# Two tiles shared by both batches, and a last tile of 384 columns in both layers

## The chip, the cores and the metric

The kernel runs on one core of one Trainium2 chip. The metric is the device time of one execution, in microseconds (us). The engines are called by their names and by the short forms of the profile: TensorE (PE, its weight loads PEld), VectorE (DVE), ScalarE (ACT), GpSimd (POOL) and SyncE (SP, which issues the DMAs here).

## The reference

The input x has 2 batches of 3008 rows and 256 columns. The reference takes a Fourier transform over the rows and one over the columns, keeps the real part, and sends the 6016 rows that result through two layers, each with a hidden width of 2048:

```python
X = np.fft.fft(x, axis=1)
X = np.fft.fft(X, axis=2)
x = X.real.astype(np.float32).reshape(B * S, D)
h = x @ w_in                                    # first layer, 256 -> 2048
g = np.where(h >= 1, h, np.where(h <= -1, 0.0, (h + 1) ** 2 / 4))
x = g @ w_out                                   # 2048 -> 256
h = x @ w_in2                                   # second layer
g = np.maximum(0.01 * h, h)
return g @ w_out2
```

## The kernel before

The transform over 3008 = 47 x 64 rows is done in two steps. The first step (`stage1`) multiplies by a 47-point transform whose columns are the residues k2, of which 0 to 23 are computed; it writes a DRAM scratch with one group of 128 rows for each batch and k2. The second step (`stage2`) multiplies by the 64-point transform with its twiddles. The mirrored rows, those of 47 - k2, are not transformed: they come out of the first layer as even part minus odd part, where the computed rows are even part plus odd part. For k2 = 0 there is no mirrored row to deliver.

From there on the work goes by 12 tiles. A tile holds four groups of 64 rows (`PAIRS` = 256 columns) and, behind them, the 256 mirrored columns, so a full tile has `ROWS` = 512 columns. Tiles 0 to 5 are of batch 0, tiles 6 to 11 of batch 1; tile 5 holds k2 = 0 to 3 of batch 0, tile 11 those of batch 1. In tile 5 all 512 columns are computed and the 64 mirrored ones of k2 = 0 are not stored. In tile 11 `cols2` cuts the second layer to 448 columns, and the first layer has 512.

Each tile goes through 16 units of 128 hidden values in each layer, so each layer has 192 units. Unit 176 is the first of tile 11. All products are made of three matmuls, since each operand is split into a high and a low half: high by high, high by low, low by high. One unit has four pieces on TensorE:

- `hidden1` (first layer, in): 6 matmuls of 256 columns
- `sum1` (first layer, out): 6 matmuls of as many columns as the tile has
- `hidden2` (second layer, in): 6 matmuls of `cols2` columns
- `sum2` (second layer, out): for each 128 rows of the tile 3 matmuls of 256 columns, so 12 in all. In tile 11 the fourth group has 64 rows, and still 3 matmuls of 256 columns. The rows stand as stationary operand, that is as the weights of the load.

The order is written out by hand. A slot g of each engine's program issues `hidden2` of unit g - 19, `sum1` of unit g - 3, `sum2` of unit g - 20 and `hidden1` of unit g. So the second layer runs one tile and three units behind the first, and behind the last unit of the first layer there is a stretch, called the drain here, in which only `hidden2` and `sum2` of tile 11 are left: `hidden2` of a unit, then `sum2` of the unit before it. In the drain `hidden2` alternates between two PSUM banks (p_h2, which the profile calls p_h, and p_eo).

Behind `hidden2` of a unit stands a chain over the other engines: ScalarE multiplies by 0.01 (`leaky`, L691), VectorE takes the maximum (L814), ScalarE rounds the high half (L698), and GpSimd subtracts it to get the low half (`split_g2`, L373). `sum2` needs the high half first and the low half for its last matmuls. Each engine works its instructions in the order of its program; waits are on semaphores that count finished units. At the end of a tile ScalarE and VectorE copy the result out of two PSUM banks into y_out (L714 and L841), and SyncE stores it (L309 and L314).

Of the kernel before, what the change touches and what calls it, by code (L numbers as in the profile page):

```python
# [39 lines left out]
def fft_mlp_mlp(nc, x, w_in1, w_out1, w_in2, w_out2, f47, twid, coltf, out):  # L40
# [5 lines left out]
    with ctx:  # L46
# [131 lines left out]
        def cols2(n):  # L178

            return ROWS if n // FB < TILES - 1 else ROWS - R1  # L180

# [27 lines left out]
        def _(sp):  # L209
# [68 lines left out]
            for q in range(2):  # L278
                load_z(q, q)
            load_m(0)  # L280
# [23 lines left out]
            def store_y(tile, bt):  # L304
                k2 = tile * -4 + (4 * (TILES // 2 - 1) + 2 * TILES * bt)
                mir = tile * 4 + (R2 - 3 - 4 * (TILES // 2 - 1) - 2 * TILES * bt)
                sp.wait_ge(y2_act, tile + 1)
                for q in range(2):
                    sp.dma_start(out_v[bt * R1:(bt + 1) * R1, bass.ds((k2 + 2 * q) * D, 2 * D)],  # L309
                                 y_out[q * R1:(q + 1) * R1, 0:2, :].rearrange("p r d -> p (r d)")).then_inc(y_written, 16)  # L310
                sp.wait_ge(y2_dve, tile + 1)
                for q in range(2):
                    n = 1 if q == 1 and isinstance(tile, int) and tile % (TILES // 2) == TILES // 2 - 1 else 2
                    sp.dma_start(out_v[bt * R1:(bt + 1) * R1, bass.ds((mir + 2 * q) * D, n * D)],  # L314
                                 y_out[q * R1:(q + 1) * R1, 2:2 + n, :].rearrange("p r d -> p (r d)")).then_inc(y_written, 16)

            def slot(g, j, bt):
                if FOLD_SLOT.get(g - 1, (0, 0))[1] == 1:
                    store_m(FOLD_SLOT[g - 1][0])
                c = batch1_chunk(g, 3)  # L320
                if c is not None and c + RING < 2 * NCH:
                    load_x(c + RING)
                c = batch1_chunk(g, 4)
                if c is not None:
                    store_stage1(c)
                if FOLD_SLOT.get(g - 2, (0, 0))[1] == 1:
                    load_m(FOLD_SLOT[g - 2][0])
# [12 lines left out]
                if g % FB == 0 and 0 < g < UNITS:  # L340
                    load_xm(g // FB + j)
                if g % FB == 4 and g >= LAG_B2 + FB:
                    store_y(g // FB - 2 + j, bt)

            for g in range(LOOP0):
                slot(g, 0, 0)
            for b in range(2):
                sp.wait_ge(s1_out[b], 16 * (NCH // RING + NCH // 2))
            with sp.Fori(0, 4) as j:
                for g in range(LOOP0, LOOP0 + FB):  # L350
                    slot(g, j, 0)
# [12 lines left out]
        def _(pool):  # L364
# [28 lines left out]
        def _(pe):  # L393
# [209 lines left out]
        def _(act):  # L603
# [67 lines left out]
            def split_g1(l, j):  # L671
                act.wait_ge(g1_done, l + 1 + FB * j)
                if l > 1:
                    act.wait_ge(b1_done, l - 1 + FB * j)
                nc.scalar.copy(g1_hi[l % 2][:], h1[l % 4][:]).then_inc(g1_hi_done, 1)  # L675

            def upper(m, j):

                act.wait_ge(h1_done, m + 1 + FB * j)
                if m > 1:  # L680
                    act.wait_ge(g1_done, m - 1 + FB * j)
                nc.scalar.activation(a1[m % 2][:], h1[m % 4][:], ACT.Relu, bias=half[:],  # L682
                                     scale=0.5).then_inc(a1_done, 1)
# [16 lines left out]
            def slot(g, j):  # L700
# [16 lines left out]
                if g % FB == 2 and FB < g < UNITS + FB:  # L717
# [4 lines left out]
                    for d in range(2):  # L722
                        nc.scalar.copy(y1_hi[:, d, :], p_y1[d][:]).then_inc(y1_hi_done, 1)  # L723
                if g % FB == 12 and g < UNITS - FB:
# [24 lines left out]
        def _(dve):  # L749
# [54 lines left out]
            def split_g1(l, j):  # L804
                dve.wait_ge(g1_hi_done, l + 1 + FB * j)
                if l > 1:
                    dve.wait_ge(b1_done, l - 1 + FB * j)
                nc.vector.tensor_tensor(g1_lo[l % 2][:], h1[l % 4][:], f32(g1_hi[l % 2][:]),  # L808
                                        ALU.subtract).then_inc(g1_lo_done, 1)

            def maximum(n2, j):
# [3 lines left out]
                                        ALU.max).then_inc(g2_done, 1)  # L815

            def slot(g, j):

                n, m, l, n2, l2 = g - 1, g - 2, g - LAG_B1, g - LAG_A2, g - LAG_B2
                h, f = h1[n % 4], n % FB  # L820
# [15 lines left out]
                if g % FB == 4 and g >= LAG_B2 + FB:  # L836
                    tile = g // FB - 2
                    dve.wait_ge(b2_done, FB * (tile + 1 + j))
                    if tile > 0:
                        dve.wait_ge(y_written, 64 * (tile + j))  # L840
                    nc.vector.tensor_copy(y_out[:, 2:4, :].rearrange("p r d -> p (r d)"), p_y2[1][:]).then_inc(y2_dve, 1)  # L841
                if 0 <= n < UNITS:
                    dve.wait_ge(e_done, n + 1 + FB * j)
                    nc.vector.tensor_tensor(h[:, 0:PAIRS], e_full[n % 2][:], eo_bank(n)[:, PAIRS:ROWS], ALU.add)
                    nc.vector.tensor_tensor(h[:, ROWS - 1:PAIRS - 1:-1], e_full[n % 2][:], eo_bank(n)[:, PAIRS:ROWS],  # L845
                                            ALU.subtract).then_inc(h1_done, 1)
                if 0 <= n2 < UNITS:
                    maximum(n2, j)
                if 0 <= m < UNITS:
                    dve.wait_ge(top_done, m + 1 + FB * j)  # L850
                    nc.vector.scalar_tensor_tensor(h1[m % 4][:], a1[m % 2][:], 1.0, h1[m % 4][:], ALU.min,  # L851
                                                   ALU.mult).then_inc(g1_done, 1)
                if g % FB == 2 and FB < g < UNITS + FB:
                    tile = g // FB - 1
                    for d in range(2):
                        dve.wait_ge(y1_hi_done, 2 * (tile + j) + d + 1)
                        nc.vector.tensor_tensor(y1_lo[:, d, :], p_y1[d][:], f32(y1_hi[:, d, :]),
                                                ALU.subtract).then_inc(y1_lo_done, 1)
# [61 lines left out]
```

## Time and profile before

| | us |
|---|---|
| time, median of 3 runs (1060.4 to 1061.86) | 1061.66 |
| time of the profiled execution | 1057.88 |
| its span, first to last instruction | 1056.1 |
| TensorE busy | 1019.5 (97%) |
| VectorE busy | 778.9 (74%) |
| ScalarE busy | 517.2 (49%) |
| GpSimd busy | 250.2 (24%) |

The profile is of one execution, whose time is 1.78 us longer than its span. A matmul's busy time is longer than its distance to the next one, because matmuls overlap; how fast they follow each other is read from the starts in the timeline. Names in the rows are out<-in, buffer numbers left out. The granted clock of the whole execution is 0.995 of full speed.

### The profile page before, as it was taken

The page shows a single profiled execution, that of the slowest core. Times are in us where ns is not written, and L with a number is a line of the kernel's source. Part 1 is how long each engine was busy: PE and PEld are TensorE (multiplying, and loading weights), DVE is VectorE, ACT ScalarE, POOL GpSimd, SP SyncE. Part 2 cuts the span into 40 slices and gives each one's busy share as a digit, 9 for nine tenths or more (in the row PEclk, how much of TensorE's full clock was granted, in tenths as well). Part 3 has the DMA queues.
Part 4 walks back from the last instruction along what each step waited for, and adds up shares of the span by engine and source line. Part 5 has one row for each costly group of instructions (what it writes and reads, how often), then busy time and mean ns, then how long its engine had stood idle before and what let it go on. Part 6 is the DMA issues. An engine that isn't in the chain of part 4 may idle for free.

```text
span 1056.1 us, 17847 instructions
## 1 busy us (share of the span) xinstructions
PE 1019.5 (97%) x6056; PEld 884.3 (84%) x6056; DVE 778.9 (74%) x1466; ACT 517.2 (49%) x912; POOL 250.2 (24%) x200
## 2 busy tenths in 40 slices
PE   5897799999999999999999999999999999999997
PEld 2465588888888888888888888888888888888897
DVE  3598888877877877877877777777787787787631
ACT  3454555544544544554544544554454454554443
POOL 1000022222222222222222222222222222222243
PEclk9999999999999999999999999999999999999999
DMA  9752230010020020020010010010010010000000
GB/s 273 217 160 65 75 90 21 16 41 1 7 50 0 5 50 0 5 50 0 5 50 0 5 47 0 5 50 0 5 50 0 5 50 0 5 20 1 1 20 19
DMA packets 25100, 38.63 MB, mean 37 GB/s; under 512 B 3327, under 2 KB 16522, under 8 KB 25070
## 3 DMA queue, kind: packets, MB, share of 16 engines
q1 hardware_dynamic: 25070, 38.25, 13.1%
q8 instruction: 17, 0.28, 0.1%
q14 instruction: 13, 0.11, 0.0%
HBM read 25.76 MB, written 12.47 MB: 36 GB/s over the span
## 4 chain that ended last, share of the span: by engine, by line
PE 92%; DVE 3%; issue 2%; ACT 1%; DMA 1%; SPq 0%; ACTq 0%; DVEq 0%
PE p_h L395 24%; PE p_y2a L395 14%; PE p_y2b L395 14%; PE p_eo L395 13%; PE p_y1a L395 12%; PE p_y1b L395 12%; PE p_so L395 1%; PE p_se L395 1%; DMA stage_scratch<-s 1%; DVE x_eo L761 0%; DMA x_raw<-x 0%; DVE h L831 0%; ACT s L622 0%; ACT wo_hi L614 0%; DVE h L851 0%
## 5 line engine op out<-in xcount | busy, mean ns | idle before, releaser
L373 POOL TENSOR_TENSOR g_lo<-g,g_hi 128x512 fp32r<-128x512 f32 (+1 forms) x192 | 246.4, 1283 | 799.0 <-DVE g_lo L808 772.6
L691 ACT ACTIVATE g<-p_h 128x512 f32<-128x512 f32 (+1 forms) x184 | 109.5, 595 | 261.9 <-PE p_h L395 261.9
L827 DVE SCALAR_TENSOR_TENSOR e_full<-xm,w1m,p_eo 128x256 f32<-128x256 f32 x183 | 87.8, 480 | 191.5 <-PE p_eo L395 191.4
L698 ACT CAST g_hi<-g 128x512 fp32r<-128x512 f32 (+1 forms) x192 | 118.6, 618 | 186.3 <-DVE g L814 186.3
L851 DVE SCALAR_TENSOR_TENSOR h<-a,h 128x512 f32<-128x512 f32 x192 | 159.1, 829 | 0.0
L395 PE MATMUL p_h<-y_hi,wi_hi 128*128 128x512 f32 (+1 forms) x368 | 144.6, 393 | 0.8 <-ACT y_hi L723 0.8
L395 PE MATMUL p_h<-y_hi,wi_lo 128*128 128x512 f32 (+1 forms) x368 | 144.2, 392 | 0.0
L395 PE MATMUL p_h<-y_lo,wi_hi 128*128 128x512 f32 (+1 forms) x368 | 142.9, 393 | 0.0
L682 ACT ACTIVATE a<-h,half 128x512 f32<-128x512 f32 x192 | 138.2, 720 | 9.5 <-DVE h L845 9.5
L814 DVE TENSOR_TENSOR g<-p_h,g 128x512 f32<-128x512 f32 (+1 forms) x184 | 125.1, 680 | 17.7 <-ACT g L691 17.7
L831 DVE TENSOR_TENSOR h<-h,a 128x512 f32<-128x512 f32 x192 | 131.3, 684 | 1.5 <-ACT a L682 1.4
L808 DVE TENSOR_TENSOR g_lo<-h,g_hi 128x512 fp32r<-128x512 f32 x192 | 131.4, 684 | 0.7 <-ACT g_hi L675 0.7
L675 ACT CAST g_hi<-h 128x512 fp32r<-128x512 f32 x192 | 116.0, 604 | 0.0
L395 PE MATMUL p_y2a<-wo_hi,g_hi 128*128 128x256 f32 x384 | 99.9, 282 | 0.5 <-ACT g_hi L698 0.5
L395 PE MATMUL p_y2b<-wo_hi,g_hi 128*128 128x256 f32 (+1 forms) x384 | 99.8, 281 | 0.0
L395 PE MATMUL p_y2b<-wo_lo,g_hi 128*128 128x256 f32 (+1 forms) x384 | 99.5, 282 | 0.0
L395 PE MATMUL p_y2a<-wo_lo,g_hi 128*128 128x256 f32 x384 | 99.2, 280 | 0.0
L395 PE MATMUL p_y1a<-g_hi,wo_hi 128*128 128x512 f32 x192 | 80.2, 417 | 3.6 <-ACT g_hi L675 3.6
L395 PEld LDWEIGHTS p_h<-y_hi,wi_lo 128*128 128x128 f32 x368 | 69.2, 188 | 15.2
L395 PEld LDWEIGHTS p_y2a<-wo_hi,g_hi 128*128 128x128 f32 x384 | 72.0, 187 | 9.2 <-ACT g_hi L698 0.7
L395 PEld LDWEIGHTS p_y2a<-wo_lo,g_hi 128*128 128x128 f32 x384 | 72.2, 188 | 8.5
L395 PE MATMUL p_y1a<-g_lo,wo_hi 128*128 128x512 f32 x192 | 76.4, 398 | 1.3 <-DVE g_lo L808 1.3
(117 smaller groups left out, 2115.3 us busy)
## 6 DMA issues: line engine op xcount, KB each, us to landing
stage_scratch<-s SPq DMA_DIRECT2D x16, 384.0 KB, 3.1
z<-stage_scratch SPq DMA_DIRECT2D x24, 256.0 KB, 3.6
out<-y_out SPq DMA_DIRECT2D x46, 128.0 KB, 2.3
x_raw<-x SPq DMA_DIRECT2D x16, 320.0 KB
tw<-twid SPq DMA_DIRECT2D x24, 128.0 KB, 3.4
wi_raw<-w_in SPq DMA_DIRECT2D x4, 512.0 KB, 6.9
wo_raw<-w_out SPq DMA_DIRECT2D x4, 512.0 KB, 9.8
wraw<-w_in SPq DMA_DIRECT2D x4, 512.0 KB, 4.3
```

What stands on the lines that cost most here:

```text
L373: nc.gpsimd.tensor_tensor(g2_lo[l2 % 2][:, 0:w], g2[l2 % 2][:, 0:w], f32(g2_hi[l2 % 2][:, 0:w]), ALU.subtract).then_inc(g2_lo_done, 1)
L395: return nc.tensor.matmul(ps, lhsT, rhs, start=start, stop=stop, skip_group_check=skip)
L675: nc.scalar.copy(g1_hi[l % 2][:], h1[l % 4][:]).then_inc(g1_hi_done, 1)
L682: nc.scalar.activation(a1[m % 2][:], h1[m % 4][:], ACT.Relu, bias=half[:], scale=0.5).then_inc(a1_done, 1)
L691: nc.scalar.mul(g2[n2 % 2][:, 0:w], h2_bank(n2)[:, 0:w], 0.01).then_inc(leak_done, 1)
L698: nc.scalar.copy(g2_hi[n2 % 2][:, 0:w], g2[n2 % 2][:, 0:w]).then_inc(g2_hi_done, 1)
L808: nc.vector.tensor_tensor(g1_lo[l % 2][:], h1[l % 4][:], f32(g1_hi[l % 2][:]), ALU.subtract).then_inc(g1_lo_done, 1)
L814: nc.vector.tensor_tensor(g2[n2 % 2][:, 0:w], h2_bank(n2)[:, 0:w], g2[n2 % 2][:, 0:w], ALU.max).then_inc(g2_done, 1)
L827: nc.vector.scalar_tensor_tensor(e_full[n % 2][:], xm[:], w1m[:, f:f + 1], eo_bank(n)[:, 0:PAIRS], ALU.mult, ALU.add).then_inc(e_done, 1)
L831: nc.vector.tensor_tensor(h1[m % 4][:], h1[m % 4][:], a1[m % 2][:], ALU.max).then_inc(top_done, 1)
L851: nc.vector.scalar_tensor_tensor(h1[m % 4][:], a1[m % 2][:], 1.0, h1[m % 4][:], ALU.min, ALU.mult).then_inc(g1_done, 1)
```

## The change

Tiles 5 and 11 are no longer of one batch each. Tile 5 holds k2 = 2 and 3 of both batches, tile 11 holds k2 = 0 and 1 of both. Within tile 11 the first 128 columns are k2 = 0 of the two batches, and no mirrored rows are needed for them, so the tile has 512 - 2 x 64 = 384 columns. This width holds in the second layer and, new, in the first layer behind `hidden1`: `sum1`, the activation steps and the splits of tile 11 work on 384 columns, and the second h of a unit (the mirrored half) on 128. `sum2` of tile 11 has three groups of rows. The low halves of tile 11 (`split_g2`) are computed by VectorE, in the slot of the maximum, where GpSimd did them a slot later. SyncE loads and stores the two tiles with strides over both batches, and more of its tiles are written out of their loops. The twiddles and the columns of the 47-point transform are put in the new order.

```diff
+SHARED = {TILES // 2 - 1: 2, TILES - 1: 0}
...
         def cols2(n):
-            return ROWS if n // FB < TILES - 1 else ROWS - R1
+            return ROWS if n // FB < TILES - 1 else ROWS - 2 * R1
...
+            def load_z(m, q, tile):
+                if isinstance(tile, int) and tile in SHARED:
+                    src = z_v[:, K2H - 2 - SHARED[tile] + q:BATCH * K2H:K2H, :]
+                else:
+                    src = z_v[:, bass.ds(m * 2, 2), :]
+                sp.dma_start(z[q][:], src).then_inc(z_in[q], 16)
...
+            def store_shared(tile):
+                k2 = SHARED[tile]
+                sp.wait_ge(y2_act, tile + 1)
+                for b in range(BATCH):
+                    sp.dma_start(out_v[b * R1:(b + 1) * R1, k2 * D:(k2 + 2) * D],
+                                 y_out[b * R1:(b + 1) * R1, 0:2, :].rearrange("p r d -> p (r d)")).then_inc(y_written, 16)
+                sp.wait_ge(y2_dve, tile + 1)
+                n = 2 if k2 > 0 else 1
...
-            with sp.Fori(0, 4) as j:
+            with sp.Fori(0, 2) as j:
                 for g in range(LOOP0, LOOP0 + FB):
                     slot(g, j, 0)
-            for g in range(LOOP0, LOOP0 + FB):
-                slot(g, 4, 0)
-            with sp.Fori(5, LOOPS) as j:
+            for j in range(2, 5):
+                for g in range(LOOP0, LOOP0 + FB):
+                    slot(g, j, 0)
+            with sp.Fori(5, LOOPS - 1) as j:
...
-                if 0 <= l2 < UNITS:
+                if 0 <= l2 < UNITS - FB:
...
+                    w = cols2(n)
-                        product_hi(p_y1[d][:], wo1_hi[:, f, cd], wo1_lo[:, f, cd], g1_hi[n % 2][:],
+                        product_hi(p_y1[d][:, 0:w], wo1_hi[:, f, cd], wo1_lo[:, f, cd], g1_hi[n % 2][:, 0:w],
...
-                        last = mm(p_y1[d][:], wo1_hi[:, f, d * P:(d + 1) * P], g1_lo[n % 2][:],
+                        last = mm(p_y1[d][:, 0:w], wo1_hi[:, f, d * P:(d + 1) * P], g1_lo[n % 2][:, 0:w],
...
                     if cols2(n2) < ROWS:
-                        groups2[3] = (p_y2[1][0:R1, D:2 * D], slice(3 * P, cols2(n2)), 3)
+                        groups2 = groups2[:3]
...
+            def split_g2(n2):
+                w = cols2(n2)
+                if n2 == UNITS - FB:
+                    dve.wait_ge(g2_lo_done, n2)
+                dve.wait_ge(g2_hi_done, n2 + 1)
+                dve.wait_ge(b2_done, n2 - 1)
+                nc.vector.tensor_tensor(g2_lo[n2 % 2][:, 0:w], g2[n2 % 2][:, 0:w], f32(g2_hi[n2 % 2][:, 0:w]),
+                                        ALU.subtract).then_inc(g2_lo_done, 1)
...
-                    nc.vector.tensor_copy(y_out[:, 2:4, :].rearrange("p r d -> p (r d)"), p_y2[1][:]).then_inc(y2_dve, 1)
+                    r = 4 if tile < TILES - 1 else 3
+                    nc.vector.tensor_copy(y_out[:, 2:r, :].rearrange("p r d -> p (r d)"),
+                                          p_y2[1][:, 0:(r - 2) * D]).then_inc(y2_dve, 1)
...
-                    nc.vector.tensor_tensor(h[:, ROWS - 1:PAIRS - 1:-1], e_full[n % 2][:], eo_bank(n)[:, PAIRS:ROWS],
-                                            ALU.subtract).then_inc(h1_done, 1)
+                    p0 = ROWS - cols2(n)
+                    nc.vector.tensor_tensor(h[:, ROWS - 1 - p0:PAIRS - 1:-1], e_full[n % 2][:, p0:PAIRS],
+                                            eo_bank(n)[:, PAIRS + p0:ROWS], ALU.subtract).then_inc(h1_done, 1)
                 if 0 <= n2 < UNITS:
                     maximum(n2, j)
+                    if n2 >= UNITS - FB:
+                        split_g2(n2)
```

The other steps of the first layer on ScalarE and VectorE (`upper`, `split_g1`, the product that ends the activation, the splits of y1) get the same `[:, 0:w]` with w = `cols2` of the unit.

Three places show how instructions move. The first is VectorE from the last split of y1 on, at the start of the drain. Before, the maxima (g<-p_h, g<-p_eo) follow one another, and the copy into y_out of tile 10 stands between the first two:

```order
L857 TENSOR_TENSOR y_lo<-p_y1b,y_hi 128x512
L814 TENSOR_TENSOR g_0<-p_h,g_0 128x448
L841 COPY y_out<-p_y2b 128x512
L814 TENSOR_TENSOR g_1<-p_eo,g_1 128x448
L814 TENSOR_TENSOR g_0<-p_h,g_0 128x448
```

With the change a low half (g_lo) follows each maximum, and the copy of tile 10 stands behind the first of them:

```order
L903 TENSOR_TENSOR y_lo<-p_y1b,y_hi 128x384
L842 TENSOR_TENSOR g_0<-p_h,g_0 128x384
L851 TENSOR_TENSOR g_lo<-g_0,g_hi 128x384
L881 COPY y_out<-p_y2b 128x512
L842 TENSOR_TENSOR g_1<-p_eo,g_1 128x384
L851 TENSOR_TENSOR g_lo<-g_1,g_hi 128x384
```

Sixteen low halves that stood at the end of GpSimd's program are now 16 of VectorE's, one behind each maximum.

The second place is TensorE in the drain, `sum2` of one unit and the first matmul of the `hidden2` behind it. Before:

```order
L395 MATMUL p_y2b<-wo_hi,g_hi 128x256
L395 MATMUL p_y2b<-wo_lo,g_hi 128x256
L395 MATMUL p_y2b<-wo_hi,g_hi 64x256
L395 MATMUL p_y2b<-wo_lo,g_hi 64x256
L395 MATMUL p_y2a<-wo_hi,g_lo 128x256 x2
L395 MATMUL p_y2b<-wo_hi,g_lo 128x256
L395 MATMUL p_y2b<-wo_hi,g_lo 64x256
L395 MATMUL p_eo<-y_hi,wi_hi 128x448
```

With the change:

```order
L418 MATMUL p_y2b<-wo_hi,g_hi 128x256
L418 MATMUL p_y2b<-wo_lo,g_hi 128x256
L418 MATMUL p_y2a<-wo_hi,g_lo 128x256 x2
L418 MATMUL p_y2b<-wo_hi,g_lo 128x256
L418 MATMUL p_eo<-y_hi,wi_hi 128x384
```

The three matmuls of the group of 64 rows are gone from each unit, and `hidden2` is 64 columns narrower.

The third place is TensorE in the units of tile 11's first layer, `sum1` between `hidden2` and `sum2` of tile 10. Before:

```order
L395 MATMUL p_h<-y_hi,wi_lo 128x512
L395 MATMUL p_y1a<-g_hi,wo_hi 128x512
L395 MATMUL p_y1a<-g_hi,wo_lo 128x512
L395 MATMUL p_y1b<-g_hi,wo_hi 128x512
L395 MATMUL p_y1b<-g_hi,wo_lo 128x512
L395 MATMUL p_y1a<-g_lo,wo_hi 128x512
L395 MATMUL p_y1b<-g_lo,wo_hi 128x512
L395 MATMUL p_y2a<-wo_hi,g_hi 128x256
```

With the change:

```order
L418 MATMUL p_h<-y_hi,wi_lo 128x512
L418 MATMUL p_y1a<-g_hi,wo_hi 128x384
L418 MATMUL p_y1a<-g_hi,wo_lo 128x384
L418 MATMUL p_y1b<-g_hi,wo_hi 128x384
L418 MATMUL p_y1b<-g_hi,wo_lo 128x384
L418 MATMUL p_y1a<-g_lo,wo_hi 128x384
L418 MATMUL p_y1b<-g_lo,wo_hi 128x384
L418 MATMUL p_y2a<-wo_hi,g_hi 128x256
```

The order is the same and the six matmuls of `sum1` are narrower.

## Rows read from the trace of the kernel before

**Rows 1.** The page: busy time of the engines, and granted clock in 40 slices.

```profile
PE 1019.5 (97%) x6056; PEld 884.3 (84%) x6056; DVE 778.9 (74%) x1466; ACT 517.2 (49%) x912; POOL 250.2 (24%) x200
...
PEclk9999999999999999999999999999999999999999
```

**Rows 2.** Waits: who waited for whom, us in total, times, longest.

```profile
DVE e_full L827 <- PE p_eo L395: 191.4, 159, 2.1
```

**Rows 3.** Windows: stretch, length, busy us by engine, clock, DMA.

```profile
300.00:400.00 100.00, 100.00 (x620) 89.32 (x620) 76.31 (x144) 49.26 (x86) 25.89 (x20) 1.00 0.06 14
...
1010.00:1020.00 10.00, 10.00 (x71) 9.66 (x70) 2.50 (x4) 4.26 (x8) 4.02 (x5) 1.00 0.25 54
```

**Rows 4.** Timeline of PE, one slot of tile 11's first layer: start, us.

```profile
993.06 0.39 PE L395 MATMUL p_h<-y_hi,wi_hi 128*128 128x512 f32 x1
...
994.45 0.39 PE L395 MATMUL p_y1a<-g_hi,wo_hi 128*128 128x512 f32 x1
...
995.85 0.28 PE L395 MATMUL p_y2a<-wo_hi,g_hi 128*128 128x256 f32 x1
...
997.28 0.40 PE L395 MATMUL p_h<-y_hi,wi_hi 128*128 128x512 f32 x1
```

**Rows 5.** Timeline of PE and PEld, one unit of the drain.

```profile
1042.67 0.37 PE L395 MATMUL p_h<-y_hi,wi_hi 128*128 128x448 f32 x1
...
1043.89 0.28 PE L395 MATMUL p_y2a<-wo_hi,g_hi 128*128 128x256 f32 x1
...
1044.37 0.19 PEld L395 LDWEIGHTS p_y2b<-wo_lo,g_hi 128*128 128x128 f32 x1
...
1044.49 0.14 PEld L395 LDWEIGHTS p_y2b<-wo_hi,g_hi 128*64 128x64 f32 x1
...
1045.31 0.37 PE L395 MATMUL p_eo<-y_hi,wi_hi 128*128 128x448 f32 x1
```

**Rows 6.** Timeline of ACT, DVE and POOL, the chain of one drain unit.

```profile
1041.46 0.55 ACT L691 ACTIVATE g<-p_eo 128x448 f32<-128x448 f32 x1 [0.83 <-PE p_eo L395]
...
1042.04 0.62 DVE L814 TENSOR_TENSOR g<-p_eo,g 128x448 f32<-128x448 f32 x1 [2.01 <-ACT g L691]
...
1042.69 0.57 ACT L698 CAST g_hi<-g 128x448 fp32r<-128x448 f32 x1 [0.69 <-DVE g L814]
...
1043.34 1.16 POOL L373 TENSOR_TENSOR g_lo<-g,g_hi 128x448 fp32r<-128x448 f32 x1 [1.48 <-ACT g_hi L698]
```

**Rows 7.** Timeline of ACT and DVE, the same kinds at 512 columns.

```profile
998.87 0.60 ACT L691 ACTIVATE g<-p_h 128x512 f32<-128x512 f32 x1 [0.88 <-PE p_h L395]
...
998.12 0.68 DVE L808 TENSOR_TENSOR g_lo<-h,g_hi 128x512 fp32r<-128x512 f32 x1
...
999.50 0.69 DVE L814 TENSOR_TENSOR g<-p_h,g 128x512 f32<-128x512 f32 x1 [0.70 <-ACT g L691]
```

**Rows 8.** Timeline of PE, ACT and DVE, where tile 11 follows tile 10.

```profile
1008.59 0.69 DVE L841 COPY y_out<-p_y2b 128x512 f32<-128x512 f32 x1 [0.23 <-PE p_y2b L395]
...
1008.86 0.58 ACT L714 COPY y_out<-p_y2a 128x512 f32<-128x512 f32 x1
...
1009.61 0.33 PE L395 MATMUL p_y2a<-wo_hi,g_hi 128*128 128x256 f32 x1
```

**Rows 9.** Timeline of PE, ACT and SP's queue, the end.

```profile
1046.52 0.28 PE L395 MATMUL p_y2a<-wo_hi,g_hi 128*128 128x256 f32 x1
...
1048.58 0.38 PE L395 MATMUL p_y2a<-wo_hi,g_hi 128*128 128x256 f32 x1 [0.47 <-ACT g_hi L698]
1048.80 0.28 PE L395 MATMUL p_y2a<-wo_lo,g_hi 128*128 128x256 f32 x1
...
1050.15 0.40 PE L395 MATMUL p_y2b<-wo_hi,g_lo 128*128 128x256 f32 x2
...
1050.58 0.58 ACT L714 COPY y_out<-p_y2a 128x512 f32<-128x512 f32 x1 [2.06 <-PE p_y2b L395]
...
1051.19 1.74 SPq L309 DMA_DIRECT2D out<-y_out  x2
```

More of the change, by code:

```diff
@@ L278, in _ @@
             for q in range(2):
-                load_z(q, q)
+                load_z(q, q, 0)
             load_m(0)
@@ L312, in store_y @@
                 for q in range(2):
-                    n = 1 if q == 1 and isinstance(tile, int) and tile % (TILES // 2) == TILES // 2 - 1 else 2
-                    sp.dma_start(out_v[bt * R1:(bt + 1) * R1, bass.ds((mir + 2 * q) * D, n * D)],
-                                 y_out[q * R1:(q + 1) * R1, 2:2 + n, :].rearrange("p r d -> p (r d)")).then_inc(y_written, 16)
+                    sp.dma_start(out_v[bt * R1:(bt + 1) * R1, bass.ds((mir + 2 * q) * D, 2 * D)],
+                                 y_out[q * R1:(q + 1) * R1, 2:4, :].rearrange("p r d -> p (r d)")).then_inc(y_written, 16)
+            def store_shared(tile):
[6 more added lines that the diff above has]
+                n = 2 if k2 > 0 else 1
+                for b in range(BATCH):
+                    sp.dma_start(out_v[b * R1:(b + 1) * R1, (R2 - 1 - k2) * D:(R2 - 1 - k2 + n) * D],
+                                 y_out[(1 - b) * R1:(2 - b) * R1, 2:2 + n, :].rearrange("p r d -> p (r d)")).then_inc(y_written, 16)
             def slot(g, j, bt):
@@ L342, in slot @@
                 if g % FB == 4 and g >= LAG_B2 + FB:
-                    store_y(g // FB - 2 + j, bt)
+                    tile = g // FB - 2 + j
+                    if isinstance(tile, int) and tile in SHARED:
+                        store_shared(tile)
+                    else:
+                        store_y(tile, bt)
             for g in range(LOOP0):
@@ L348, in _ @@
                 sp.wait_ge(s1_out[b], 16 * (NCH // RING + NCH // 2))
-            with sp.Fori(0, 4) as j:
+            with sp.Fori(0, 2) as j:
                 for g in range(LOOP0, LOOP0 + FB):
                     slot(g, j, 0)
-            for g in range(LOOP0, LOOP0 + FB):
-                slot(g, 4, 0)
-            with sp.Fori(5, LOOPS) as j:
+            for j in range(2, 5):
+                for g in range(LOOP0, LOOP0 + FB):
+                    slot(g, j, 0)
+            with sp.Fori(5, LOOPS - 1) as j:
                 for g in range(LOOP0, LOOP0 + FB):
                     slot(g, j, 1)
+            for g in range(LOOP0, LOOP0 + FB):
+                slot(g, LOOPS - 1, 1)
             for g in range(LOOP0 + FB * LOOPS, SLOTS + 1):
@@ L674, in split_g1 @@
                     act.wait_ge(b1_done, l - 1 + FB * j)
-                nc.scalar.copy(g1_hi[l % 2][:], h1[l % 4][:]).then_inc(g1_hi_done, 1)
+                w = cols2(l)
+                nc.scalar.copy(g1_hi[l % 2][:, 0:w], h1[l % 4][:, 0:w]).then_inc(g1_hi_done, 1)
             def upper(m, j):
@@ L681, in upper @@
                     act.wait_ge(g1_done, m - 1 + FB * j)
-                nc.scalar.activation(a1[m % 2][:], h1[m % 4][:], ACT.Relu, bias=half[:],
+                w = cols2(m)
+                nc.scalar.activation(a1[m % 2][:, 0:w], h1[m % 4][:, 0:w], ACT.Relu, bias=half[:],
                                      scale=0.5).then_inc(a1_done, 1)
@@ L722, in slot @@
                     for d in range(2):
-                        nc.scalar.copy(y1_hi[:, d, :], p_y1[d][:]).then_inc(y1_hi_done, 1)
+                        w = cols2(tile * FB)
+                        nc.scalar.copy(y1_hi[:, d, 0:w], p_y1[d][:, 0:w]).then_inc(y1_hi_done, 1)
                 if g % FB == 12 and g < UNITS - FB:
@@ L856, in slot @@
                         dve.wait_ge(y1_hi_done, 2 * (tile + j) + d + 1)
-                        nc.vector.tensor_tensor(y1_lo[:, d, :], p_y1[d][:], f32(y1_hi[:, d, :]),
+                        w = cols2(tile * FB)
+                        nc.vector.tensor_tensor(y1_lo[:, d, 0:w], p_y1[d][:, 0:w], f32(y1_hi[:, d, 0:w]),
                                                 ALU.subtract).then_inc(y1_lo_done, 1)
@@ L880, in transform_constants @@
     tau = 2 * np.pi
-    order = np.array([4 * (TILES // 2 - 1 - i) + 2 * half + q for i in range(TILES // 2) for q in range(2)
-                      for half in range(2)])
+    order = [4 * (TILES // 2 - 1 - i) + 2 * half + q for i in range(TILES // 2 - 1) for q in range(2)
+             for half in range(2)]
+    shared = [[SHARED[tile] + q for q in range(2)] for tile in sorted(SHARED)]
+    tiles = np.array([k2 for pair in shared for k2 in order + [v for v in pair for b in range(BATCH)]])
+    order = np.array(order + [v for pair in shared for v in pair])
     ang = tau * (np.outer(np.arange(R2), order) % R2) / R2
```

23 lines of the change are left out of this document (12 added, 11 removed).

## The prediction

> **What bounds the kernel now.** I read the page first. It gives TensorE 97% of the span and VectorE 74%, with the granted clock at full speed in all 40 slices [rows 1], so this is a kernel bound by TensorE unless some stage says otherwise. The stages come next, in the windows: between 300 and 400 us TensorE is busy for all of the 100 us and VectorE for 76 of them; in the drain (1010 to 1020 us) TensorE is still busy for all of the 10 us, VectorE for 2.50 and ScalarE for 4.26 [rows 3]. The list of waits says who waits for whom in the loop: VectorE waits for `hidden1` on TensorE 159 times, 191.4 us together, so 1.2 us in each slot [rows 2]. The other engines run behind TensorE and not ahead of it. What the change is worth is therefore what it takes off TensorE's own stream, as long as no chain behind it becomes longer than that stream, and what it does to the last microseconds, in which TensorE is not busy.
>
> A busy time of 0.39 us says little of a matmul, since matmuls overlap; the pitch is read from the starts. Six matmuls of 512 columns take 994.45 - 993.06 = 1.39 us in `hidden2` and 995.85 - 994.45 = 1.40 in `sum1`, which is 0.2325 us each; the twelve of 256 columns in `sum2` take 997.28 - 995.85 = 1.43, 0.119 each [rows 4]. In the drain six of 448 columns take 1.22 us, 0.2033 each, and the twelve of `sum2` 1043.89 to 1045.31, 1.42 us or 0.1183 each [rows 5]. A straight line through 256 and 512 columns gives 0.2041 at 448, where 0.2033 was measured, so the pitch follows the columns. No matmul of this kernel has 384 columns. Its bounds are the neighbours, 0.119 (256) and 0.2033 (448); the line gives 0.1758 and the measured 448 lies a little below it, so I take 0.1755.
>
> **The change part by part.**
>
> `sum1` of tile 11: 16 units of 6 matmuls go from 512 to 384 columns: 96 x (0.2325 - 0.1755) = 5.47 us. These slots still hold `hidden2`, `sum2` and `hidden1` in full, so a slot shrinks by 0.34 us. VectorE's load shrinks too: four instructions of a unit become 128 columns shorter at about 0.00105 us a column (the maximum goes from 0.69 to 0.62 between 512 and 448 [rows 6, 7]), 0.54 us. Its idle 1.2 us in a slot grows, and the whole 5.47 counts.
>
> `hidden2` of tile 11: 96 matmuls from 448 to 384 columns: 96 x (0.2033 - 0.1755) = 2.67 us, all of them in the drain.
>
> `sum2` of tile 11: three matmuls less in each unit. That the group had 64 rows does not make them cheap: a weight load of 64 takes 0.14 us instead of 0.19 [rows 5], but the matmul moves the same 256 columns, and the twelve have one pitch. It is 3 x 0.1183 = 0.355 us a unit. Of the 16 units, 14 lie ahead of the end of the last `hidden2` (call that moment T): 14 x 0.355 = 4.97 us. The other two lie in the tail and are counted there.
>
> The drain's pitch goes by this from 1.22 + 1.42 = 2.64 us to 1.05 + 1.065 = 2.12. Is the chain behind `hidden2` quick enough? At 448 columns it takes 0.55 (ScalarE), 0.62 (VectorE), 0.57 (ScalarE), 1.16 (GpSimd), with hand-overs of about 0.03 to 0.08 [rows 6]. At 384 columns I work out 0.50, 0.555 and 0.52 by the slopes between 448 and 512 [rows 6, 7]. VectorE's own low half is not in the trace of the drain, but the same subtraction is in the first layer, 0.68 us at 512 columns [rows 7], so 0.55 at 384; its bounds are 0.42 (0.69 less 256 columns at that slope) and the 0.68. VectorE and ScalarE now form a ring: maximum, high half, low half, next maximum, 0.555 + 0.52 + 0.55 and three hand-overs, 1.70 us. The next `leaky` runs beside the low half. 1.70 is below 2.12, so TensorE stays the bound. Seen from the end of a `hidden2`, the high half is ready after 0.20 + 0.50 + 0.03 + 0.555 + 0.03 + 0.52 + 0.06 = 1.89 us, and TensorE asks for it after 2.12; the low half after 2.47, asked for after 2.83. If VectorE's low half cost the upper bound, it would still be in time.
>
> The low halves moved from GpSimd: at 384 columns GpSimd would take between 0.99 (1.16 x 384/448) and 1.16 us, so the low half would be ready at 2.97 to 3.13 against 2.83. A late low half shifts the next unit too, so it costs half of the lateness per unit, 0.07 to 0.15; with 15 units and 0.3 to 0.4 in the tail that is 1.4 to 2.7 us which the move avoids; it is contained in the pitch of 2.12 above. The Trainium skill ("Perfetto Trace Analysis", section "Optimizing Scalar/DVE Operations") warns that GpSimd and VectorE share an SBUF read port, so that moving work between the two might not help. By that rule alone the sum would be about 2 us smaller, 11.8. The rows disagree for this kind of operation: 0.68 us for 512 columns on VectorE, 1.16 for 448 on GpSimd [rows 6, 7].
>
> Where tile 11 follows tile 10, the move costs something. Queued behind the first low half on VectorE is the copy of tile 10 into y_out, and `sum2` of unit 176 waits for that copy at its third group. Before, the copy ran from 1008.59 to 1009.28 and `sum2` started at 1009.61 right behind `hidden2` [rows 8]. Count from the end of `hidden2` of unit 176: the low half ends at 2.41, the copy at 2.41 + 0.61 = 3.02, and TensorE reaches the third group at 1.42 + 1.05 + 4 x 0.118 = 2.94. A wait of about 0.14 us, against a first pitch that was 0.05 too long before: I put 0.1 against the gain. The maximum of the next unit, queued behind the copy, is ready for its `sum2` with some 0.4 us to spare.
>
> The tail: before, T is 1046.52; `sum2` of the last unit restarts at 1048.58 when its high half has come, the last two matmuls start at 1050.15 (0.12 apart), and ScalarE starts the copy at 1050.58, 0.31 after the last start [rows 9]. That is 4.06 us from T. After, the high half is there at 1.89, six matmuls take 0.71 and about 0.1 for the slower restart (1048.58 to 1048.80), so the low half (ready at 2.47) is asked for at 2.70 and makes no wait; the last of three starts at 2.94, the copy at 3.25. The gain is 0.81. Behind the copy SyncE issues the same four stores, the first two after ScalarE's copy, whose width is unchanged [rows 9]: 0.
>
> On SyncE the loads and stores of tiles 5 and 11 have other strides and more tiles are unrolled. No engine that TensorE waits for is held by it in the loop, where TensorE is busy without a break [rows 3]. I cost it at 0; if a transfer came late in each of four unrolled tiles by one slot's slack (1.2 us [rows 2]), it would be up to 5 us.
>
> The sum: 5.47 + 2.67 + 4.97 + 0.81 - 0.1 = 13.8 us. The span goes from 1056.1 to 1042.3, and the execution from 1057.88 to 1044.1. The median of the runs shown is 1061.66, 3.8 us above the profiled execution; nothing in the trace says which part differs, and the drain is no likelier than the rest, so I subtract the same 13.8 from the median: 1047.8.
>
> **The rivals.**
>
> A: 384 columns are not on the line. If a matmul held 448's pitch of 0.2033, `sum1` would give 96 x 0.029 = 2.8 and `hidden2` nothing; with 4.97 + 0.81 the sum is 8.5, so 1053.2. Against it: 256, 448 and 512 lie on one line [rows 4, 5]. At 256's pitch the other way, the drain would be bound by the ring at 1.70: 10.9 + 16 x 0.94 + 0.8, about 26 us; nothing speaks for that.
>
> B: the weight loads set the pace, one for each matmul, busy 84% of the span [rows 1]. Then narrower operands give nothing and only the 48 matmuls that vanish count: 4.97 and the tail's 0.81 with a third of a microsecond more, 6.1 us, so 1055.6. Against it: loads of 64 and 128 rows leave one pitch, and loads of one size go with pitches from 0.118 to 0.2325 [rows 4, 5]. The Trainium skill ("TensorE: Matmul & The Clock Gate", section "Back-to-back issue gap") says that in a real stream the spacing is set by weight load and matmul together, which would favour this rival; the trace's line over the columns does not agree.
>
> C: the ring of VectorE and ScalarE, or its hand-overs, sets the drain's pitch, say 2.35 instead of 2.12. The drain then gives 16 x 0.29 = 4.6, with 5.5 and 0.8 it is 10.9: 1050.8. For it: VectorE blocks on ScalarE between maximum and low half. Against it: 0.42 us of slack per unit.
>
> D: slower than before. The chain of one unit no longer overlaps with the next: if the maximum behind a low half also held back `hidden2` of the next unit, a unit would take the whole of `leaky`, ring and `hidden2`, 0.20 + 0.53 + 1.70 + 1.05 = 3.48 us. Sixteen units at 0.84 more than now cost 13.4, against 5.5 of `sum1`: 1069.6. It decides from a pitch of 2.98 on. Against it: two banks alternate, and `hidden2` waits for the maximum of two units before.
>
> E: the change does what it says, but other differences between executions cover it, as the 3.8 us between profile and median might: no change, 1061.
>
> **How the numbers follow.** The forecast has 0.77, A 0.06, B 0.04, C 0.08, D 0.02, E 0.03. A difference within 0.2% (2.1 us) is about what a measurement of this kernel can't tell from no change. The forecast's own range is 1043.9 (the profiled execution less the sum, with 0.2 of rounding) to 1050; with C inside and a part of A, 1043.5 to 1052. Faster: forecast, A, B and C, 0.95; same 0.03; slower 0.02.
>
> **What would show it.** Six matmuls of 384 columns should take 1.05 us in `sum1` and `hidden2`; units of the drain should follow at 2.12 us with TensorE busy throughout; the gap from the last `hidden2` to the last copy should be 3.25 us; `sum2` of unit 176 should have a wait of some 0.1 us in its middle. The forecast is wrong if the drain's pitch is above 2.3 us, if 384 columns take more than 0.19 us, or if TensorE waits in tile 5 or in the slots of tile 11.

## The result, and the profile after

The changed kernel takes 1046.93 us (median of four runs, 1045.69 to 1048.18), the kernel before 1061.6 (1060.4 to 1061.86). The ratio is 0.9872, 95% interval 0.986 to 0.9884. The profiled execution of the changed kernel takes 1046.87 us with a span of 1045.1, 11.0 us less than the span before.

The page says that TensorE still bounds the kernel: 48 matmuls fewer and 11.0 us less busy, the others little changed except GpSimd [rows 1].

```profile
PE 1008.5 (96%) x6008; PEld 878.0 (84%) x6008; DVE 779.8 (75%) x1482; ACT 512.1 (49%) x912; POOL 231.7 (22%) x184
```

The windows of the changed kernel (columns as in [rows 3]) show the loop as before and, in the drain, GpSimd empty, VectorE at half, TensorE without a break:

```profile
300.00:400.00 100.00, 100.00 (x619) 89.28 (x618) 75.92 (x144) 49.14 (x86) 24.63 (x20) 1.00 0.06 17
1010.00:1020.00 10.00, 10.00 (x72) 10.00 (x72) 5.25 (x10) 4.69 (x10) 0.00 (x0) 1.00 0.06 14
```

To find where the time went, I cut both spans at five starts that exist in every kernel here: the first `sum2` of the program, near 130 us (A), the `sum2` of slot 173 (B), `hidden2` of unit 176 (C), the end of the last `hidden2` (T, the start of the `sum2` behind it), ScalarE's last copy (K). All are read from the timeline. A, B and C before (T and K are in [rows 9]):

```profile
130.48 0.28 PE L395 MATMUL p_y2a<-wo_hi,g_hi 128*128 128x256 f32 x1
...
902.24 0.28 PE L395 MATMUL p_y2a<-wo_hi,g_hi 128*128 128x256 f32 x1
...
1005.73 0.37 PE L395 MATMUL p_h<-y_hi,wi_hi 128*128 128x448 f32 x1
```

A, B, C and T in the changed kernel (K is shown below):

```profile
133.14 0.28 PE L418 MATMUL p_y2a<-wo_hi,g_hi 128*128 128x256 f32 x1
...
904.90 0.29 PE L418 MATMUL p_y2a<-wo_hi,g_hi 128*128 128x256 f32 x1
...
1003.54 0.34 PE L418 MATMUL p_h<-y_hi,wi_hi 128*128 128x384 f32 x1
...
1036.93 0.28 PE L418 MATMUL p_y2a<-wo_hi,g_hi 128*128 128x256 f32 x1
```

| us | before | after | difference |
|---|---|---|---|
| start to A | 130.48 | 133.14 | +2.66 |
| A to B, mostly the loop | 771.76 | 771.76 | 0.00 |
| B to C, first layer of tile 11 | 103.49 | 98.64 | -4.85 |
| C to T, drain | 40.79 | 33.39 | -7.40 |
| T to K, tail | 4.06 | 3.24 | -0.82 |
| K to end, stores | 5.52 | 4.93 | -0.59 |
| span | 1056.1 | 1045.1 | -11.0 |

The gain behind A is 13.66 us, and 2.66 of it is hidden in these two profiles by a start-up that was longer in the second one. In that start-up TensorE, which is not busy throughout there, was granted less clock, as the windows show, first of the kernel before and then of the changed one (columns as in [rows 3]; a clock of 1.00 is the full 2.4 GHz, and less means that TensorE had 1.2 GHz for a part of the stretch):

```profile
20.00:40.00 20.00, 14.57 (x45) 7.44 (x46) 4.43 (x6) 8.56 (x16) 0.00 (x0) 0.91 0.62 211
...
110.00:120.00 10.00, 8.87 (x33) 6.21 (x33) 7.65 (x16) 4.25 (x7) 0.00 (x0) 0.83 0.31 94
```

```profile
20.00:40.00 20.00, 14.27 (x30) 6.14 (x29) 4.44 (x7) 8.56 (x16) 0.00 (x0) 0.83 0.62 214
...
110.00:120.00 10.00, 9.54 (x34) 7.24 (x34) 6.89 (x15) 3.16 (x6) 0.00 (x0) 0.68 0.23 68
```

One slot of tile 11's first layer in the changed kernel, on TensorE (compare [rows 4]):

```profile
978.16 0.39 PE L418 MATMUL p_h<-y_hi,wi_hi 128*128 128x512 f32 x1
...
979.55 0.34 PE L418 MATMUL p_y1a<-g_hi,wo_hi 128*128 128x384 f32 x1
...
980.61 0.28 PE L418 MATMUL p_y2a<-wo_hi,g_hi 128*128 128x256 f32 x1
...
982.74 0.39 PE L418 MATMUL p_h<-y_hi,wi_hi 128*128 128x512 f32 x1
```

`sum1` takes 1.06 us instead of 1.40. The slot takes 4.58 us, where one with 512 columns takes 4.93 (933.06 to 937.99 below); the slot of [rows 4], 4.22 us long, is one of the last three, which have no `hidden1`. But the starts of `sum1` and `sum2` at the beginning of tile 11 show that not all its slots are so:

```profile
933.06 0.39 PE L418 MATMUL p_y1a<-g_hi,wo_hi 128*128 128x512 f32 x1
934.46 0.29 PE L418 MATMUL p_y2a<-wo_hi,g_hi 128*128 128x256 f32 x1
...
937.99 0.39 PE L418 MATMUL p_y1a<-g_hi,wo_hi 128*128 128x512 f32 x1
939.39 0.28 PE L418 MATMUL p_y2a<-wo_hi,g_hi 128*128 128x256 f32 x1
...
942.91 0.34 PE L418 MATMUL p_y1a<-g_hi,wo_hi 128*128 128x384 f32 x1
943.97 0.28 PE L418 MATMUL p_y2a<-wo_hi,g_hi 128*128 128x256 f32 x1
```

The slots at 933 and 938 are units 176 and 177, the first two of tile 11, with 512 columns. They are the last two slots of the hardware loop, whose code serves nine tiles and has one width; `cols2` sees the number of the unit in the first turn. The 384 columns begin with the third unit.

One unit of the drain, TensorE first, then the chain of one unit on the other engines (compare [rows 5, 6]):

```profile
1029.54 0.34 PE L418 MATMUL p_h<-y_hi,wi_hi 128*128 128x384 f32 x1
...
1030.59 0.28 PE L418 MATMUL p_y2a<-wo_hi,g_hi 128*128 128x256 f32 x1
...
1031.66 0.34 PE L418 MATMUL p_eo<-y_hi,wi_hi 128*128 128x384 f32 x1
```

```profile
1028.67 0.49 ACT L717 ACTIVATE g<-p_eo 128x384 f32<-128x384 f32 x1 [0.48 <-PE p_eo L418]
...
1029.20 0.56 DVE L842 TENSOR_TENSOR g<-p_eo,g 128x384 f32<-128x384 f32 x1 [0.42 <-ACT g L717]
...
1029.79 0.52 ACT L724 CAST g_hi<-g 128x384 fp32r<-128x384 f32 x1 [0.62 <-DVE g L842]
...
1030.34 0.56 DVE L851 TENSOR_TENSOR g_lo<-g,g_hi 128x384 fp32r<-128x384 f32 x1 [0.58 <-ACT g_hi L724]
```

`hidden2` takes 1.05 us, `sum2` 1.07, the unit 2.12. The low half ends at 1030.90, and TensorE asks for it 0.4 us later (0.71 behind 1030.59). ScalarE idles 0.48 us before `leaky`, waiting for TensorE: the ring has slack.

Where tile 11 follows tile 10 (compare [rows 8]):

```profile
1006.50 0.56 DVE L851 TENSOR_TENSOR g_lo<-g,g_hi 128x384 fp32r<-128x384 f32 x1 [0.64 <-ACT g_hi L724]
1006.98 0.68 DVE L881 COPY y_out<-p_y2b 128x512 f32<-128x512 f32 x1
```

```profile
1007.47 0.28 PE L418 MATMUL p_y2a<-wo_lo,g_hi 128*128 128x256 f32 x1
1007.72 0.39 PE L418 MATMUL p_y2b<-wo_hi,g_hi 128*128 128x256 f32 x1
1007.94 0.28 PE L418 MATMUL p_y2b<-wo_lo,g_hi 128*128 128x256 f32 x1
```

The copy ends at 1007.66 and the third group starts at 1007.72, 0.25 us behind its forerunner instead of 0.12. The pitch to the next matmul is 0.22 instead of 0.12: a wait costs 0.10 us more than its length.

The end (compare [rows 9]):

```profile
1038.81 0.39 PE L418 MATMUL p_y2a<-wo_hi,g_hi 128*128 128x256 f32 x1 [0.65 <-ACT g_hi L724]
1039.03 0.28 PE L418 MATMUL p_y2a<-wo_lo,g_hi 128*128 128x256 f32 x1
...
1039.62 0.40 PE L418 MATMUL p_y2a<-wo_hi,g_lo 128*128 128x256 f32 x2
...
1040.17 0.58 ACT L740 COPY y_out<-p_y2a 128x512 f32<-128x512 f32 x1 [1.42 <-PE p_y2b L418]
...
1040.78 1.11 SPq L325 DMA_DIRECT2D out<-y_out  x2
```

From T (1036.93) `sum2` of the last unit restarts at 1.88 us with its high half, the matmuls on the low half start at 2.69 without a wait, the copy at 3.24.

### The profile page after: what moved, and what is told of

Read it like the earlier page. It is cut to its first block, busy times and chain, and to the rows that moved or that the text cites. A ratio compares the mean times of both kernels' runs of the same rounds, so it can differ in the third digit from the quotient of the medians.

```text
span 1045.1 us, 17676 instructions
## 1 busy us (share of the span) xinstructions
PE 1008.5 (96%) x6008; PEld 878.0 (84%) x6008; DVE 779.8 (75%) x1482; ACT 512.1 (49%) x912; POOL 231.7 (22%) x184
## 3 DMA queue, kind: packets, MB, share of 16 engines
q1 hardware_dynamic: 25070, 38.25, 13.3%
## 4 chain that ended last, share of the span: by engine, by line
PE 92%; DVE 3%; issue 2%; ACT 1%; DMA 1%; SPq 0%; ACTq 0%; DVEq 0%
PE p_h L418 25%; PE p_y2a L418 14%; PE p_y2b L418 13%; PE p_eo L418 13%; PE p_y1a L418 12%; PE p_y1b L418 12%; PE p_so L418 1%; PE p_se L418 1%; DMA stage_scratch<-s 1%; DMA x_raw<-x 0%; DVE x_eo L788 0%; DVE h L869 0%; ACT s L646 0%; ACT wo_hi L638 0%; DVE h L896 0%
## 5 line engine op out<-in xcount | busy, mean ns | idle before, releaser
L396 POOL TENSOR_TENSOR g_lo<-g,g_hi 128x512 fp32r<-128x512 f32 x176 | 227.9, 1295 | 772.8 <-DVE g_lo L836 770.8
L896 DVE SCALAR_TENSOR_TENSOR h<-a,h 128x512 f32<-128x512 f32 (+1 forms) x192 | 156.9, 817 | 0.0
L708 ACT ACTIVATE a<-h,half 128x512 f32<-128x512 f32 (+1 forms) x192 | 136.8, 712 | 9.5 <-DVE h L887 9.5
L869 DVE TENSOR_TENSOR h<-h,a 128x512 f32<-128x512 f32 (+1 forms) x192 | 129.6, 675 | 1.5 <-ACT a L708 1.4
L836 DVE TENSOR_TENSOR g_lo<-h,g_hi 128x512 fp32r<-128x512 f32 (+1 forms) x192 | 129.5, 675 | 0.6 <-ACT g_hi L700 0.6
L700 ACT CAST g_hi<-h 128x512 fp32r<-128x512 f32 (+1 forms) x192 | 114.5, 596 | 0.0
L418 PE MATMUL p_y2b<-wo_hi,g_hi 128*128 128x256 f32 x368 | 96.2, 282 | 0.0
L418 PE MATMUL p_y2b<-wo_lo,g_hi 128*128 128x256 f32 x368 | 95.7, 282 | 0.0
L418 PE MATMUL p_y1a<-g_hi,wo_hi 128*128 128x512 f32 (+1 forms) x192 | 79.6, 415 | 3.6 <-ACT g_hi L700 3.6
L418 PE MATMUL p_y2a<-wo_hi,g_lo 128*128 128x256 f32 x384 | 77.5, 283 | 0.0
```

The lines of the kernel that those rows point to most:

```text
L396: nc.gpsimd.tensor_tensor(g2_lo[l2 % 2][:, 0:w], g2[l2 % 2][:, 0:w], f32(g2_hi[l2 % 2][:, 0:w]), ALU.subtract).then_inc(g2_lo_done, 1)
L418: return nc.tensor.matmul(ps, lhsT, rhs, start=start, stop=stop, skip_group_check=skip)
L700: nc.scalar.copy(g1_hi[l % 2][:, 0:w], h1[l % 4][:, 0:w]).then_inc(g1_hi_done, 1)
L708: nc.scalar.activation(a1[m % 2][:, 0:w], h1[m % 4][:, 0:w], ACT.Relu, bias=half[:], scale=0.5).then_inc(a1_done, 1)
L836: nc.vector.tensor_tensor(g1_lo[l % 2][:, 0:w], h1[l % 4][:, 0:w], f32(g1_hi[l % 2][:, 0:w]), ALU.subtract).then_inc(g1_lo_done, 1)
L869: nc.vector.tensor_tensor(h1[m % 4][:, 0:w], h1[m % 4][:, 0:w], a1[m % 2][:, 0:w], ALU.max).then_inc(top_done, 1)
```

## The experiments

The theory is the prediction's: the gain is TensorE's shorter stream in tile 11 and in the tail, of which the move of the low halves is worth some 2 us. The rivals were that the move gains nothing, that the slots of tile 11 are bound by something else, and that the start-up belongs to the change. The first four kernels ran together against the kernel before, which took 1060.16 us there (median of 11).

**e1_shared_again**: the changed kernel, without an edit.

> The changed kernel once more, as the base of this comparison. If the gain is TensorE's shorter stream in tile 11 and the tail, the profile again gives 4.85 us less than before from the `sum2` of slot 173 to unit 176's `hidden2` (98.64 instead of 103.49 us), 7.4 us less from there to the end of the last `hidden2` (33.39 instead of 40.79), 0.8 less to ScalarE's copy and 0.6 less behind it: 13.65 together, and against before 0.987. The rival says that the two profiles' start-ups (2.66 us apart at the first slots of the loop) belong to the change: then the loop starts at about 133 us again here. If the start-up only varies from execution to execution, it can lie anywhere between 130 and 134 us.

Measured: ratio 0.989 (0.9875 to 0.9904), median 1047.96. A at 131.80, B to C 98.63, C to T 33.40, T to K 3.24, K to end 4.94. Each stretch behind A comes again to 0.03 us (A to B is 771.79); A does not.

**e2_low_on_gpsimd**: the low halves of tile 11 back on GpSimd.

```diff
-                if 0 <= l2 < UNITS - FB:
+                if 0 <= l2 < UNITS:
...
                     maximum(n2, j)
-                    if n2 >= UNITS - FB:
-                        split_g2(n2)
```

> The changed kernel with the low halves of tile 11 back on GpSimd, 384 columns wide. Theory: GpSimd takes about 1.03 us instead of VectorE's 0.56, so TensorE, which asks for a unit's low half 1.0 us after its high half, waits some 0.17 us in every other unit of the drain (1.2 to 1.4 us in all) and 0.3 us more in the tail, less 0.2 us that the copy of tile 10 no longer waits behind the first low half: 1.2 to 1.6 us slower than e1. Rival, after the rule that work moved between these two engines gains nothing: the same time as e1 within 0.3 us, and no waits of TensorE in the drain.

Measured: ratio 0.9902 (0.9888 to 0.9916), median 1049.77. C to T 34.89 and T to K 3.63, so 1.49 + 0.39 = 1.88 us more than e1; B to C unchanged (98.64). The intervals of e1 and e2 overlap, so the 1.88 rests on the marks. Two units of its drain on TensorE, and GpSimd's low half:

```profile
1031.85 0.34 PE L418 MATMUL p_h<-y_hi,wi_hi 128*128 128x384 f32 x1
...
1033.49 0.28 PE L418 MATMUL p_y2b<-wo_lo,g_hi 128*128 128x256 f32 x1
1033.75 0.51 PE L418 MATMUL p_y2a<-wo_hi,g_lo 128*128 128x256 f32 x2
1034.09 0.28 PE L418 MATMUL p_y2b<-wo_hi,g_lo 128*128 128x256 f32 x1
1034.21 0.34 PE L418 MATMUL p_eo<-y_hi,wi_hi 128*128 128x384 f32 x1
...
1036.33 0.34 PE L418 MATMUL p_h<-y_hi,wi_hi 128*128 128x384 f32 x1
```

```profile
1032.68 1.01 POOL L396 TENSOR_TENSOR g_lo<-g,g_hi 128x384 fp32r<-128x384 f32 x1 [1.34 <-ACT g_hi L724]
```

One unit takes 2.36 us and the next 2.12. In the long one the low half ends at 1033.69, and the matmul that needs it starts 0.26 behind its forerunner, 0.14 late, with 0.10 for the restart on top. That waits come in every other unit was expected; the restart was not in the sum, which is why 1.88 stands outside the 1.2 to 1.6. The rival falls: VectorE needs 0.56 us where GpSimd needs 1.01. The Trainium skill ("Perfetto Trace Analysis", section "Optimizing Scalar/DVE Operations") says that offloading between these two engines might not help; in this drain it helped, by the 1.88 us.

**e3_layer1_full**: the first layer of tile 11 at 512 columns in every unit; `cols1` takes the place of `cols2` in `sum1`, the activation and the splits of the first layer.

```diff
+        def cols1(n):
+            return ROWS
...
-                    w = cols2(n)
+                    w = cols1(n)
```

> The changed kernel with the first layer of tile 11 at 512 columns in all its units again; the second layer stays at 384. Theory: `sum1` is worth 0.346 us in each of the 14 units that got 384 columns (not 16: units 176 and 177 lie in the hardware loop's code, which has 512), so 4.85 us slower than e1, all between slot 181 and the drain; drain and tail as in e1. Rival, that the narrower vector work of these slots gives something too: more than 5.5 us. Rival, that the slots were bound by something else than `sum1`: under 3 us.

Measured: ratio 0.9921 (0.9908 to 0.9934), median 1051.2. B to C 103.49, to the hundredth that of the kernel before, so 4.86 us more than e1; C to T 33.39, T to K 3.25. The intervals of e1 and e3 don't overlap. The edit widens `sum1` and the vector work of these units together; that the gain is TensorE's is read from `sum1` itself: its 0.34 us (1.40 less 1.06) in 14 units make 4.8 of the 4.86, which leaves next to nothing for the vector work.

**e4_peeled**: 384 columns from the first unit on, and the copy of tile 10 ahead of the first low half.

```diff
+PEELED = LOOPS - 1
...
-            with pe.Fori(0, LOOPS) as j:
+            with pe.Fori(0, PEELED) as j:
...
-            for g in range(LOOP0 + FB * LOOPS, SLOTS):
+            for g in range(LOOP0 + FB * PEELED, SLOTS):
...
                                           p_y2[1][:, 0:(r - 2) * D]).then_inc(y2_dve, 1)
+                    if tile == TILES - 2:
+                        split_g2(UNITS - FB)
...
-                    if n2 >= UNITS - FB:
+                    if n2 > UNITS - FB:
```

The loop is cut so on TensorE, VectorE, ScalarE and GpSimd, and the waits on r_out and r_done, which only the loop's code had, are kept for the tile that is written out.

> The changed kernel with two additions: one more tile of the units is written out of the hardware loop on TensorE, VectorE, ScalarE and GpSimd, so that units 176 and 177 have 384 columns in the first layer too; and VectorE makes its copy of tile 10 before the first low half of tile 11. Theory: 2 x 0.346 = 0.69 us less before the drain and 0.25 us less inside `sum2` of unit 176, so 0.9 us faster than e1, 0.1%, visible in the trace's marks rather than in the times. Rival: the longer straight code costs fetches of instructions, and gives back the 0.9 or more.

Measured: ratio 0.9876 (0.9862 to 0.9891), median 1046.58. B to C 97.94, 0.69 less than e1; C to T 33.16, 0.24 less; A to B 771.77. VectorE and TensorE where tile 11 follows tile 10:

```profile
1005.92 0.69 DVE L882 COPY y_out<-p_y2b 128x512 f32<-128x512 f32 x1 [0.35 <-PE p_y2b L419]
1006.53 0.55 DVE L852 TENSOR_TENSOR g_lo<-g,g_hi 128x384 fp32r<-128x384 f32 x1
```

```profile
1007.18 0.28 PE L419 MATMUL p_y2a<-wo_lo,g_hi 128*128 128x256 f32 x1
1007.29 0.28 PE L419 MATMUL p_y2b<-wo_hi,g_hi 128*128 128x256 f32 x1
```

The third group follows at 0.11 us, without a wait. The 0.9 us are in the marks; the intervals of e1 and e4 overlap, so the times alone do not show them. The rival falls: A to B, whose last slots are now written out, is as long as in e1, and B to C is shorter by what was worked out. By the marks it is the best kernel here.

**e5_before_again**: the kernel before, without an edit, profiled once more.

> The kernel before, profiled once more. Two things of the two first profiles are not explained by TensorE's stream: the loop started at 130.48 us before and between 131.80 and 134.43 in five profiles with shared tiles, and the two stores behind ScalarE's last copy took 1.74 us to issue before and 1.11 in all the others. If the start-up only varies from execution to execution, the first `sum2` of the loop lies anywhere from 130 to 135 us here, and from there to unit 176's `hidden2` it is again 875.25 us. If the change itself delays the start-up by 2 us or so, it lies at 130.5 again. If the 1.74 us belong to the program, they are there again; if they were chance, it is 1.1.

Measured: one run, 1059.9 us. A lies at 132.89, and from there to C it is 875.27 us. The two stores take 1.32 us to issue, and K to end is 5.09. Two profiles of one kernel thus differ by 2.41 us in A, and the ranges of the two kernels overlap (130.48 to 132.89 in three profiles with the old tiles, 131.80 to 134.43 in five with the new). The profile with the earliest A has a granted clock of 0.995 over its span, that with the latest 0.989 (e2). So the 2.66 us need no cause in the change, though a small part of it is not excluded; why the clock falls in some executions more than in others was not tried. The times agree with that. With the kernel before, 26 executions have their granted clock on record, and with the changed one 8; a straight line of the time over the clock, with one slope for both, puts them 13.3 us apart at the same clock, an estimate that is good to some 0.6 us. Of the 0.59 us of the stores, some 0.4 were chance of the first profile, whose first two stores took 1.74 us to issue. From the copy's start to the end of the last issue it is 3.20 us here and 3.00 in the changed kernel, so 0.2 us remain. With this profile as the base, the gain behind A is 13.25 us.

**e6_before_low_on_vector**: the kernel before with the low halves of tile 11 on VectorE alone, by the same `split_g2`, at 448 columns.

```diff
-                if 0 <= l2 < UNITS:
+                if 0 <= l2 < UNITS - FB:
...
                     maximum(n2, j)
+                    if n2 >= UNITS - FB:
+                        split_g2(n2)
```

> The kernel before with one part of the change alone: the low halves of tile 11 on VectorE, at 448 columns. Theory: at a pitch of 2.64 us TensorE never waited for GpSimd's low half in the drain, so the pitch stays and nothing is gained there; the copy of tile 10 now stands behind the first low half (about 0.1 us lost), and in the tail the 0.28 us of wait for the low half go (0.2 to 0.3 gained): 0.1 to 0.2 us faster in the marks, no difference in the times. Rival, that the move by itself shortens the drain as in e2 against e1: 1.9 us faster, from fewer waits of TensorE.

Measured: ratio 1.0004 (0.9994 to 1.0014), median 1059.53 against 1059.29. C to T is 41.09, 0.30 more than before, all of it inside `sum2` of unit 176, where the copy again stands behind the low half; T to K is 3.77, 0.29 less. VectorE's copy, and TensorE's last matmul ahead of the wait, the one behind it and the next:

```profile
1009.93 0.68 DVE L850 COPY y_out<-p_y2b 128x512 f32<-128x512 f32 x1
```

```profile
1010.36 0.28 PE L395 MATMUL p_y2a<-wo_lo,g_hi 128*128 128x256 f32 x1
1010.67 0.39 PE L395 MATMUL p_y2b<-wo_hi,g_hi 128*128 128x256 f32 x1
1010.90 0.28 PE L395 MATMUL p_y2b<-wo_lo,g_hi 128*128 128x256 f32 x1
```

The wait is 0.19 us (0.31 less the pitch of 0.12) and its restart 0.10, where about 0.1 was expected for both; so the 0.1 to 0.2 us that the marks were to gain came out at 0. The move alone gains nothing: at a pitch of 2.64 us the drain's other units keep their length, so GpSimd's 1.16 was hidden there. With the narrower tile the move is worth 1.88.

## Why the prediction was right, point by point

- **The bound.** Right: but for the wait at 1007.72, TensorE is busy without a break from A to T, and what is taken off its stream comes back in full. For `sum1` e3 shows it; `hidden2` and `sum2` were not narrowed alone, and their shares are read from the rows of the drain. One reading behind it was too coarse: a 9 of PEclk in [rows 1] is 90% or more, and not full speed in all slices. The windows give 1.00 in the loop and in the drain, on which the sum rests, and 0.91 and 0.83 in the start-up. The pitch of 384 columns was taken as 0.1755 us; measured is 1.06 / 6 = 0.177 in `sum1` and 1.05 / 6 = 0.175 in `hidden2`.
- **`sum1`, 5.47 us.** This term was mis-sized: 4.85 measured. The step that failed is "16 units of 6 matmuls go from 512 to 384 columns": it is 14 units, because the hardware loop's code covers units 176 and 177. The order of the instructions would have told it, had I counted its rows of 384 columns and not looked at one slot. e4 makes the other two narrow and gets 0.69.
- **`hidden2` and `sum2`, 2.67 + 4.97 less 0.1 for the new wait.** 7.54 forecast, 7.40 measured. The copy came 0.13 us late where 0.14 was worked out; the restart of 0.10 behind a wait, which the prediction counted in the tail, was missing here (e4 regains 0.24).
- **The chain in the drain.** Right to a few hundredths: `leaky` 0.49, maximum 0.56, high half 0.52, low half 0.56, where 0.50, 0.555, 0.52 and 0.55 were worked out; the pitch is 2.12.
- **The low halves.** 1.4 to 2.7 us was said, 1.88 was measured (e2), and the reason holds: it pays because the pitch fell (e6).
- **The tail.** 0.81 forecast, 0.82 measured. The stores were put at 0; some 0.2 us is theirs, and whether their new addresses do it was not tried.
- **The rivals.** A and B fall with the pitch of 384 columns, C and D with the pitch of the drain, E with the ratio. What E was about is real, though: the start-up moves by up to 4 us from profile to profile, and the sum by the two first profiles alone is 11.0 instead of 13.66. The prediction found nothing in the trace that says why the median lay 3.8 us above the profile; the times on record say that a good part goes with the granted clock (1057.4 to 1057.9 us at 0.995, 1062.0 at 0.989).
- **Luck.** That 13.66 stands so near the 13.8 is in part luck: `sum1` came out 0.62 short and the drain 0.14, and the stores, put at 0, gave 0.59, most of it chance. With e5 as the base it is 13.25. The medians are 14.67 us apart here and 12.20 in e1, so the time's coming within 1 us of 1047.8 says less than the terms do.

## What to carry to other kernels

Where one engine is busy without a break, price a change by the pitch of that engine's instructions and by their count, and count the instructions that really change: a hardware loop's code has one shape, so the last turns of a loop keep the old width unless they are written out. Moving work to a faster engine pays only where something waits for the slower one; here it was worth nothing at a pitch of 2.64 us and 1.9 us at 2.12. Compare profiles by marks inside the program rather than by their spans, since a start-up that varies by 4 us covers effects of 1 us that the marks give to a few hundredths; and compare times at the same granted clock where it is on record.

## What the runs showed of the hardware that was not expected

A matmul that follows a wait has a longer pitch to the next one: 0.22 us instead of 0.12 behind waits of 0.13 to 0.65 us (1007.72 and 1038.81 in the changed kernel; the same in e2 and e6), so each of these waits cost 0.10 us beside its length; why was not tried. The granted clock stayed at full speed through the wait of 0.65 us in the tail, as the pitch of 0.12 us behind 1039.03 shows. In the start-up, where TensorE was busy for 14 to 15 of 20 us, it did not: 0.91 in one profile and 0.83 in another between 20 and 40 us.
